# Attention outputs scaled by VectorE out of PSUM, in place of a ScalarE copy and a GpSimd product

### What is the reference?

```python
scores = q @ k.T / sqrt(64)                      # 4 batches, 8 heads, 576 tokens, head size 64
gamma = 1 - 2.0 ** (-5 - arange(8))
ret = scores * where(rel >= 0, gamma ** rel, 0)  # rel = row - column
x = (ret @ v) as [2304, 512]
xn = x / sqrt(mean(x * x) + 1e-6) * rms_g
y = (silu(xn @ w_gate) * (xn @ w_val)) @ w_out   # 512 -> 1536 -> 512
h = y @ w_in                                     # 512 -> 2048
g = where(h >= 1, h, where(h <= -1, 0, (h + 1) ** 2 / 4))
out = g @ moe2_w_out
```

### Which lines change?

VectorE gets `attended(u)`: one multiply that reads the output from PSUM, multiplies by the table and writes `xr`. It stands behind `next_states(u + 1)` in VectorE's program, and the last one behind `tile_sum(1, T1)`. ScalarE's `attended` and GpSimd's `decay` go, with the semaphore `s_x`; ScalarE's square now waits for `s_ev`. GpSimd's remainders of tile 0 and of the first weight block keep their waits and are no longer placed between products.

```diff
--- before.py
+++ after.py
@@ -309,7 +309,6 @@
         s_st0 = sem("s_st0")
         s_st = sem("s_st")
         s_ev = sem("s_ev")
-        s_x = sem("s_x")
 
         s_sq = sem("s_sq")
         s_ss = sem("s_ss")
@@ -1100,15 +1099,9 @@
                     act.wait_ge(s_ob, u - 1)
                 act.activation(a_S[:, u % 2, 0, :], b_kv[:, 0:HD], ACT.Copy).then_inc(s_st0, 1)
 
-            def attended(u):
-                b, p = u // NP, u % NP
-                act.wait_ge(s_ob, u + 1)
-                act.activation(xr[b][:, p, :].rearrange("p (h t) -> p h t", h=2), b_ob[:, :, 0:HALF],
-                               ACT.Copy).then_inc(s_ev, 1)
-
             def square(u):
                 b, p = u // NP, u % NP
-                act.wait_ge(s_x, u + 1)
+                act.wait_ge(s_ev, u + 1)
                 if b and p == 0:
                     act.wait_ge(s_ss, b)
                 act.activation(sq[:, p, :], xr[b][:, p, :], ACT.Square).then_inc(s_sq, 1)
@@ -1169,8 +1162,6 @@
                     decayed(u + 1)
                 if u in (6, 10):
                     root(u // NP - 1)
-                if u:
-                    attended(u - 1)
                 if u > 1:
                     square(u - 2)
 
@@ -1194,7 +1185,6 @@
             square(NA - 2)
             unit_hi(0, S3)
             unit_hi(0, A22)
-            attended(NA - 1)
 
             def copy(g, n):
 
@@ -1564,6 +1554,17 @@
                         in1=b_kv[:, c * HD:(c + 1) * HD],
                         op0=ALU.mult, op1=ALU.add).then_inc(s_st, 1)
 
+            def attended(u):
+
+                b, p = u // NP, u % NP
+                if u < NP:
+                    dve.wait_ge(d_qdec[u], 16)
+                dve.wait_ge(s_ob, u + 1)
+                dve.tensor_tensor(xr[b][:, p, :].rearrange("p (h c t) -> p h c t", h=2, t=C),
+                                  b_ob[:, :, 0:HALF].rearrange("p h (c t) -> p h c t", t=C),
+                                  qdec_s[:, p, :].unsqueeze(1).unsqueeze(1).to_broadcast([P, 2, 3, C]),
+                                  ALU.mult).then_inc(s_ev, 1)
+
             def inverse(b):
                 dve.wait_ge(s_rms, b + 1)
                 dve.reciprocal(rinv[b][:, :], rinv[b][:, :]).then_inc(s_ri, 1)
@@ -1684,6 +1685,8 @@
                 if u in (7, 8, 11, 12):
                     norm_half((u - 7) // 4, (u - 7) % 4)
                 next_states(u)
+                if u:
+                    attended(u - 1)
 
                 if u == 3:
                     two_rows()
@@ -1795,6 +1798,7 @@
             unit_lo(0, S1)
             unit_lo(0, A12)
             tile_sum(1, T1)
+            attended(NA - 1)
             unit_lo(0, S2)
             unit_lo(0, S4)
             tile_sum(1, T2)
@@ -2175,13 +2179,6 @@
 
         @block.gpsimd
         def _(pool):
-            def decay(u):
-                b, p = u // NP, u % NP
-                pool.wait_ge(s_ev, u + 1)
-                x = xr[b][:, p, :].rearrange("p (c t) -> p c t", c=NC)
-                pool.tensor_tensor(x, x, qdec_s[:, p, :].unsqueeze(1).to_broadcast([P, NC, C]),
-                                   ALU.mult).then_inc(s_x, 1)
-
             def unit_lo(un, i):
                 pool.wait_ge(s_wh, 7 * un + i + 1)
                 if i == 0:
@@ -2203,15 +2200,9 @@
                 for i in B_BY_POOL:
                     tile_lo(T, i)
 
-            for u in range(NA):
-                if u < NP:
-                    pool.wait_ge(d_qdec[u], 16)
-
-                if 11 <= u <= 13:
-                    tile_lo(0, B_BY_POOL[u - 11])
-                if u == 14:
-                    unit_lo(0, A11)
-                decay(u)
+            for i in B_BY_POOL:
+                tile_lo(0, i)
+            unit_lo(0, A11)
 
             pool.wait_ge(s_wl, 7)
             for un in range(1, UB):
```

### What does the profiler show before the change?

How to read it: one execution, slowest core, us unless ns; L and a number is a source line. 1 busy time by engine, 2 the same in 40 slices (tenths; PEclk the granted TensorE clock), 3 DMA queues, 4 the chain that set the end, 5 groups by cost and what they waited for, 6 DMA issues and landing times.

```text
span 857.5 us, 17375 instructions
## 1 busy us (share of the span) xinstructions
PE 845.9 (99%) x7036; PEld 812.8 (95%) x7036; DVE 674.6 (79%) x933; ACT 509.5 (59%) x775; POOL 162.4 (19%) x107
## 2 busy tenths in 40 slices
PE   8998999999999999999999999999999999999998
PEld 6888999999999999999999999999999888998887
DVE  5787976577964866988768899766667989999996
ACT  4665754545754566545334579877778944555552
POOL 1335164444954665000000000000000000000000
PEclk9999999999999999999999999999999999999999
DMA  9993133333334533552250103342446564444441
GB/s 261 259 259 93 51 105 105 106 106 105 105 106 129 166 127 118 196 169 81 86 166 15 37 28 132 124 148 111 161 150 219 189 216 142 129 124 143 128 129 69
DMA packets 109439, 113.43 MB, mean 132 GB/s; under 512 B 7344, under 2 KB 86128, under 8 KB 109360
## 3 DMA queue, kind: packets, MB, share of 16 engines
q1 hardware_dynamic: 109360, 112.33, 41.7%
HBM read 74.55 MB, written 37.75 MB: 131 GB/s over the span
## 4 chain that ended last, share of the span: by engine, by line
PE 91%; DVE 3%; DMA 2%; issue 1%; ACT 1%; SPq 0%; DVEq 0%; ACTq 0%
PE pair L838 17%; PE pair L840 16%; PE pair L839 16%; PE pair L1036 8%; PE pair L1045 5%; PE pair L928 5%; PE pair L930 5%; PE pair L929 5%; PE pair L764 2%; PE pair L1003 2%; PE pair L1002 2%; PE pair L1004 2%; PE pair L776 1%; PE pair L712 1%; PE pair L1040 1%
## 5 line engine op out<-in xcount | busy, mean ns | idle before, releaser
L838 PE MATMUL pair<-xc,wc 128*128 128x288 f32 x672 | 199.3, 297 | 0.0
L839 PE MATMUL pair<-xc,wc 128*128 128x288 f32 x672 | 198.2, 295 | 0.0
L840 PE MATMUL pair<-xc,wc 128*128 128x288 f32 x672 | 197.6, 294 | 0.0
L1208 ACT ACTIVATE cp<-pair 128x576 f32<-128x576 f32 x160 | 103.6, 647 | 150.4 <-PE pair L840 142.8
L2189 POOL TENSOR_TENSOR wc<-wt,wc 128x512 fp32r<-128x512 f32 x78 | 123.4, 1606 | 113.5 <-ACT wc L1135 96.3
L838 PE MATMUL pair<-xc,wr 128*128 128x288 f32 x448 | 132.8, 296 | 0.7 <-DVE wr L1652 0.3
L839 PE MATMUL pair<-xc,wr 128*128 128x288 f32 x448 | 132.2, 295 | 0.0
L840 PE MATMUL pair<-xc,wr 128*128 128x288 f32 x448 | 131.7, 294 | 0.0
L840 PEld LDWEIGHTS pair<-xc,wc 128*128 128x128 f32 x672 | 126.6, 188 | 0.0
L838 PEld LDWEIGHTS pair<-xc,wc 128*128 128x128 f32 x672 | 125.9, 187 | 0.5 <-issue 0.2
L839 PEld LDWEIGHTS pair<-xc,wc 128*128 128x128 f32 x672 | 126.2, 188 | 0.0
(11 more groups left out here) (173 smaller groups left out, 1714.4 us busy)
## 6 DMA issues: line engine op xcount, KB each, us to landing
b_scratch<-cb SPq DMA_DIRECT2D x32, 576.0 KB, 2.9
a_scratch<-cb SPq DMA_DIRECT2D x24, 576.0 KB, 2.9
y<-a_scratch SPq DMA_DIRECT2D x16, 864.0 KB, 5.9
wt<-wB SPq DMA_DIRECT2D x72, 128.0 KB, 2.8
bt<-b_scratch SPq DMA_DIRECT2D x28, 256.0 KB, 2.7
bt<-b_scratch SPq DMA_DIRECT2D x56, 128.0 KB, 3.0
a_k<-kT SPq DMA_DIRECT2D x16, 288.0 KB, 7.3
a_q<-qT SPq DMA_DIRECT2D x16, 288.0 KB, 6.6
```

What stands on the lines that cost most here:

```text
L838: pe.matmul(o, wh, xh, start=FIRST[i] and j == 0, stop=False, skip_group_check=True)
L839: pe.matmul(o, wh, xl, start=False, stop=False, skip_group_check=True)
L840: mm = pe.matmul(o, wl, xh, start=False, stop=j == 1, skip_group_check=True)
L1208: act.activation(copied(g, n)[:, :, :], pair[(X, Q, X, X)[n]][:, :, 0:HALF], ACT.Copy).then_inc(s_c, 1)
```

### How fast was the old version?

| | |
|---|---|
| median of 3 runs | 856.27 us (856.15 to 857.33) |
| profiled execution, its own time | 859.27 us |
| its span | 857.5 us |
| PE busy | 845.9 us, 99% |
| DVE busy | 674.6 us, 79% |
| ACT busy | 509.5 us, 59% |
| POOL busy | 162.4 us, 19% |
| chain that ended last | PE 91%, DVE 3%, DMA 2%, issue 1%, ACT 1% |

### Did it help?

Change in run time: +0.85%.

The changed kernel is slower. It took 864.42 us (median of 5 runs, 862.9 to 865.68) against 856.27 us before; the ratio is 1.0085, 95% interval 1.0066 to 1.0104. Taken again later, on 12 runs, it was 863.2 us and 1.0073 (1.0049 to 1.0096). The forecast was 857.2 us with a range up to 859.8.

The account below looks back on a forecast made before the run. TensorE, busy 845.9 of 857.5 us, was taken as the bound. About half of the 1.9 us reciprocal delay was kept, +0.9 us, giving 857.2 us, range 854.3 to 859.8.

Parts of the forecast that it names:

- What bounds it, and the price of a multiply: TensorE, busy 845.9 of 857.5 us, bounds the kernel; sixteen VectorE multiplies at 745 ns each add 11.9 us to VectorE.
- The delay of the reciprocal, forecast as 1.9 us: Unit 10: four output multiplies, 3.0 us, less 1.1 us of idle gaps, make VectorE's reciprocal and TensorE 1.9 us later.
- GpSimd, forecast as a gain: Around 84 to 91 us: without GpSimd products, VectorE's weight remainder pair drops from 2.51 towards 1.47 us, paying for the last multiplies.
- Later units have room again: Units after unit 10: outputs finish just before TensorE needs their banks, so no further delay was counted.
- The 2.29 us stall may swallow the delay: Ten microseconds after unit 10, TensorE's 2.29 us in "issue" with DMA saturated absorbs the delay if transfers fix its end.
- The clock, put at 1.4 us and only in the worst case: Slower case: nothing swallowed, the second gap lowers TensorE's clock for one unit, about 1.4 us, giving 859.6 us.

### Why was the prediction wrong?

The forecast was 857.2 us, at most 859.8; measured were 864.4 and, again, 863.2 us (ratios 1.0085 and 1.0073). The main cause: VectorE's program puts the output multiply, which waits for TensorE's crossing products, ahead of two tile sums and a reciprocal that TensorE needs, and the sums are slowed by GpSimd work that the removed products had kept away. In unit 10 TensorE waited 4.41 us for that reciprocal, against 0.27 before, and its clock fell afterwards. This wait and the slow clock are 6.0 of the 8.9 us by which the changed kernel stands behind a fast execution of before at the end of attention; 2.0 us were there earlier, in the transfer-bound units, and are not shown to belong to the change. With the reciprocal moved ahead and GpSimd's remainders held back, and all sixteen multiplies still on VectorE, the ratio was 1.0012, inside the noise of measuring the same program twice (1.0030).

**What bounds it, and the price of a multiply: right.** TensorE bounds the kernel, the multiply took 755 ns against 745 assumed, VectorE gained 11.2 us. All of the loss arose in attention: its last work on TensorE starts 8.9 us later than in an execution of before at 855.66 us, and the spans differ by 8.9 us.

**The delay of the reciprocal, forecast as 1.9 us: wrong, and this is the first step that failed.** It was worked out as four multiplies, 3.0 us, less 1.1 us of idle gaps: a sum of durations over VectorE's idle time, as if the work could slide. What matters is what each instruction waits for. Before, the sums started at 54.81 us, ahead of the end of the crossing products at 56.33, and the reciprocal followed at 56.69. Afterwards the multiply starts when the crossing products end, and all else queues behind it: 0.68 us of multiply and 3.79 us of sums. No backlog is needed for this: with the normalisation cut, so that VectorE had 3.7 us more to spare between 40 and 60 us, the wait for the reciprocal was still 4.41 us, and the ratio 1.0065. In executions where the sums did not meet GpSimd, the wait was 2.0 us, 1.7 more than before. That the forecast's 1.9 lies near this is luck: it came from a backlog that was not there. The remaining 2.4 us are the slowed sums, which the forecast had put at nothing.

**GpSimd, forecast as a gain: right off the path, wrong on it.** Removing the products did give VectorE's last remainders their 1.48 us for two back, where TensorE waited for nothing. But the products had also spaced GpSimd's other work. Without them its remainders of tile 0 start as soon as ScalarE releases them, beside the tile sums, which went from 0.75 us each to 1.99 and 1.95. Held at their old places, the sums were 0.75 again and the wait 2.0 us; the ratio was 1.0054, a step of 0.3% that the ratios alone do not settle. The Trainium skill (GPSIMD Engine Reference, Specifications) says that GpSimd shares its SBUF interfaces with VectorE, and that the two contend when a VectorE instruction has two SBUF inputs; the trace agrees on the sums, and a mask multiply with one input in PSUM kept its 0.7 us beside a GpSimd product.

**"Later units have room again": wrong as the change stood.** With the reciprocal moved ahead alone the kernel took 861.49 us, ratio 1.0078, and most of the chain of waits ran through VectorE from 39 to 73 us. A bare memset of 0.725 us in each unit, in the multiply's place, waiting for nothing and read by nothing, cost 0.65%. The forecast put VectorE at 75 to 95% busy in these units; between 40 and 65 us of the trace before it was busy for 4.42 to 4.75 of every 5.00 us, and the idle part lay earlier and later, where units wait for transfers. But this room was short by little: with the reciprocal ahead, either the normalisation cut (1.0011) or the sums kept clear of GpSimd (1.0012) brought the loss down to the noise.

**"The 2.29 us stall may swallow the delay": wrong.** That stall belonged to one profiled execution, whose own time of 859.27 us stood 3.0 us above the median. Another execution of the same kernel, at 855.66 us, did not have it at that place. Stalls of this kind stand in other traces at other places (1.4 us there, 2.1 us before 34 us in the changed kernel), so the one at unit 13 could not be counted on; for it, and for the cheaper remainders, half of the forecast delay had been struck off. The difference between the profiled time and the median stood in the table.

**The clock, put at 1.4 us and only in the worst case: the mechanism was right, the size and the chance too small.** Behind the 4.41 us gap the granted clock was 0.57, and four groups of matmuls took 2.35 us more. It was not rare: averaged over an execution, the granted clock was 0.997 or lower in 12 of the 17 executions of the changed kernel, and in 23 of 116 of the kernel before, measured beside the experiments.

The parts do not add. With the reciprocal moved ahead alone the ratio was 1.0078, with the sums kept clear of GpSimd alone 1.0054, with the normalisation cut alone 1.0065; the first with either of the others gave 1.0012 and 1.0011. Which share of the 0.7 to 0.85% belongs to order, overlap or load is therefore not a question with one answer. How often the overlap with GpSimd occurs was not measured (an execution at 860.54 us did not have it). The split with eight outputs on VectorE came out at 0.9981 (0.9961 to 1.0001), which the noise does not let one call faster.

### What carries over to other kernels?

Work that moves to another engine joins that engine's program order: ask what it waits for and what stands behind it, before adding durations to idle time. Judge slack in the units where the engine has its other work, not over the stage. Look at what the removed instructions had kept apart on the engine that they leave. If the profiled execution is slower than the median by more than the change is worth, find out what in its trace makes it so before building on that wait.

### What did the runs show of the hardware?

- Two VectorE sums with both inputs in SBUF took 1.99 and 1.95 us beside two GpSimd instructions that together took 3.28, and 0.75 us each without: 1.2 us more for each. A sum that had been running for 0.36 us when the GpSimd instruction started kept its 0.75 us (the changed kernel in its execution at 860.54 us).
- VectorE's mask multiplies, with one input in PSUM, took 1.35 us for two while a GpSimd product ran beside them, in the kernel before:

```profile
57.27 1.42 POOL L2182 TENSOR_TENSOR xr<-xr,qdec_s 128x576 f32<-128x576 f32 x1 [3.57 <-ACT xr L1106]
57.66 1.35 DVE L1547 TENSOR_TENSOR a_r<-pair,mask_s 96x576 f32<-96x576 f32 x2
```

- After a TensorE gap of 4.41 us the granted clock was 0.57 for a 5 us window, after one of 3.3 us 0.66. After gaps of 2.0 us it was 0.53 in one execution and 1.00 in another, so such a gap may or may not cost it.
- The same program, measured twice in one session, differed by 0.3% (1.0030, 1.0008 to 1.0053), with single runs from 853 to 865 us.
